# Attention values in two fp16 pieces with a power-of-two scale per head, in place of three bf16 pieces

**Profiler page.** How to read it: one execution, slowest core, us unless ns; L and a number is a source line. 1 busy time by engine, 2 the same in 40 slices (tenths; PEclk the granted TensorE clock), 3 DMA queues, 4 the chain that set the end, 5 groups by cost and what they waited for, 6 DMA issues and landing times.

```text
span 649.1 us, 13550 instructions
## 1 busy us (share of the span) xinstructions
PE 622.9 (96%) x4815; PEld 571.4 (88%) x4815; DVE 444.3 (68%) x893; ACT 368.2 (57%) x767; POOL 280.2 (43%) x242
## 2 busy tenths in 40 slices
PE   8999999999999999999899999986999999999994
PEld 5899999999999999888789899876898988998993
DVE  4788888888888888437887776762655536555620
ACT  2688888888888888613223323222564435544530
POOL 4657676767878786517635312010012010120111
PEclk8999999999999999989999999997999999999998
DMA  6777676777677742009400000007887465775300
GB/s 152 203 177 195 164 196 168 207 182 189 168 203 172 189 119 70 1 1 331 142 18 32 16 16 33 18 33 269 285 261 230 138 197 197 254 234 202 129 23 14
DMA packets 49448, 94.58 MB, mean 146 GB/s; under 512 B 10718, under 2 KB 17118, under 8 KB 49376
## 3 DMA queue, kind: packets, MB, share of 16 engines
q1 hardware_dynamic: 46496, 87.31, 46.5%
q0 software_dynamic: 2880, 6.31, 2.6%
HBM read 55.81 MB, written 18.91 MB: 115 GB/s over the span
## 4 chain that ended last, share of the span: by engine, by line
PE 43%; DVE 6%; issue 2%; DMA 1%; ACT 1%; POOL 0%; ACTq 0%; DVEq 0%; POOLq 0%; SPq 0%
PE eh_ps L1575 15%; PE ey_ps L1615 14%; PE one_ps L1230 6%; PE h_ps L136 5%; PE ext_ps L1568 1%; PE lnt_ps L144 1%; DMA x_sorted<-x,r_place 1%; DVE ln L122 1%; DVE lnt_lo L1165 1%; DVE z L106 1%; DVE neg_top L91 1%; DVE r_ranked L1130 0%; DMA x_t<-x_sorted 0%; DVE stats L109 0%; POOL out L1412 0%
## 5 line engine op out<-in xcount | busy, mean ns | idle before, releaser
L635 DVE TENSOR_TENSOR p_lo<-lnt_ps,p_hi 128x384 f16<-128x384 f32 x192 | 104.0, 550 | 21.3 <-ACT p_hi L502 19.6
L502 ACT ACTIVATE p_hi<-lnt_ps 128x384 f16<-128x384 f32 x192 | 91.7, 489 | 32.4 <-PE lnt_ps L754 31.3
L630 DVE TENSOR_REDUCE neg_max<-h_ps 128x1 f32<-128x768 f32 x96 | 91.3, 952 | 18.9 <-PE h_ps L743 18.9
L1412 POOL DMA_INDIRECT out<-x_t,info x24 | 26.7, 1112 | 175.6 <-ACT x_t L1421 130.8
L767 PE MATMUL one_ps<-v_cut,p_hi 128*128 128x192 bf16 x576 | 95.4, 246 | 0.7 <-ACT pv_sb L502 0.7
L754 PE MATMUL lnt_ps<-consts,p_exp 128*128 128x128 f32 x576 | 91.5, 278 | 1.4 <-DVE p_lo L635 0.2
L743 PE MATMUL h_ps<-KK,QQ 128*128 128x384 f32 x384 | 90.6, 358 | 0.7 <-DMA KK<-mask_rows 0.7
L526 ACT ACTIVATE p_exp<-h_ps,neg_max 128x768 f32<-128x768 f32 x96 | 86.6, 902 | 5.9 <-DVE neg_max L630 5.9
L770 PE MATMUL one_ps<-v_cut,p_lo 128*128 128x128 bf16 x576 | 79.5, 219 | 0.0
L754 PEld LDWEIGHTS lnt_ps<-consts,p_exp 128*128 128x128 f32 x576 | 68.6, 146 | 11.8 <-issue 3.9
L743 PEld LDWEIGHTS h_ps<-KK,QQ 128*128 128x128 f32 x384 | 62.5, 190 | 0.9 <-issue 0.9
(11 more groups left out here) (227 smaller groups left out, 1612.4 us busy)
## 6 DMA issues: line engine op xcount, KB each, us to landing
w_raw<-in_w SPq DMA_DIRECT2D x40, 512.0 KB, 4.7
x_t<-in_w SPq DMA_DIRECT2D x24, 512.0 KB, 4.1
x_sorted<-empty_row SPq DMA_DIRECT2D x24, 257.0 KB, 5.6
QQ<-qk_hi SPq DMA_DIRECT2D x32, 192.0 KB, 3.3
KK<-qk_hi SPq DMA_DIRECT2D x32, 192.0 KB, 3.8
x_t<-x_sorted SPq DMA_DIRECT2D x24, 256.0 KB, 4.8
qk<-in_qT SPq DMA_DIRECT2D x16, 192.0 KB, 5.0
qk<-in_kT SPq DMA_DIRECT2D x16, 192.0 KB, 5.2
```

The source lines that it names most:

```text
L502: return nc.scalar.activation(out, in_, ACT.Copy, **kw)
L630: V.tensor_reduce(neg_max[:, g % PB:g % PB + 1], both(s_ps[g % 2]), AX.XY, ALU.max, negate=True).then_inc(max_done, 1)
L635: V.tensor_tensor(p_lo[g % PB][:, TH * i:TH * (i + 1), :], t_ps[i][:, 0:HALF].rearrange("p (k q) -> p k q", q=P), p_hi[g % PB][:, TH * i:T ...
```

**Old kernel.**

| what | before |
|---|---|
| time, median of 3 runs | 652.28 us (652.23 to 653.59) |
| the profiled execution's own time | 650.86 us |
| its span in the profile | 649.1 us |
| mean granted TensorE clock | 0.981 |
| busy: TensorE | 622.9 us, 96% |
| busy: VectorE | 444.3 us, 68% |
| busy: ScalarE | 368.2 us, 57% |
| busy: GpSimd | 280.2 us, 43% |
| p_hi copies on ScalarE (x192) | 91.7 us |
| p_lo subtractions on VectorE (x192) | 104.0 us |
| p_hi x v matmuls, 192 columns (x576) | 95.4 us, mean 246 ns |
| p_lo x v matmuls, 128 columns (x576) | 79.5 us, mean 219 ns |

**Task.**

```python
# q, k, v: (2, 8, 768, 64) float32; centroids: (8, 16, 64)
mask = q_assign[:, :, :, None] == k_assign[:, :, None, :]
scores = scale * np.matmul(q, k.transpose(0, 1, 3, 2))
scores = np.where(mask, scores, -1000000000.0)
scores = scores - np.max(scores, axis=-1, keepdims=True)
attn = np.exp(scores)
attn = attn / (np.sum(attn, axis=-1, keepdims=True) + 1e-09)
attn_out = np.matmul(attn, v)
# then x = attn_out as (1536, 512) rows:
# _moe_ref (x @ w_in, softmax gate, layer norm, @ w_out), _moe2_ref (8 experts)
```

**Modification.** v is multiplied by a power of two per head, then cut into an fp16 high part and an fp16 rest, 128 columns in all. The scale comes from a sum of magnitudes: ScalarE sums |v| along each row of the head, a one-column matmul with a constant matrix sums over the rows, VectorE keeps the exponent of the result and inverts it, GpSimd scales v with it and multiplies the reciprocal of the denominator by the inverse scale. The p_hi matmul has 128 columns instead of 192, the p_lo matmul 64 instead of 128, and the copy out of PSUM 128 instead of 192. GpSimd has three operations for v instead of four, and two wide ones and a small one for the output instead of three wide ones. The load of v stands ahead of the mask's move in the queue, and the first head's cut comes later on GpSimd.

```diff
--- before.py
+++ after.py
@@ -159,6 +159,9 @@
     LAG = 2
     PB = 4
     PX = 3
+    VS = 4
+    SHRINK, ROOM = 2.0 ** -17, 2.0 ** 3
+    LEAST = 2.0 ** -80
     AWAKE = (17, 5, 18, 40)
     SCALE = float(D) ** -0.5
     FF, DM = a["w_in"].shape[1], a["w_out"].shape[1]
@@ -178,8 +181,13 @@
         QQ = [sb(f"QQ{s}", [P, 2, S], F32R) for s in range(2)]
         KK = [sb(f"KK{s}", [P, 2, S], F32R) for s in range(2)]
         v_raw = [sb(f"v_raw{s}", [P, T, D], F32) for s in range(2)]
-        v_cut = [sb(f"v_cut{s}", [P, T, 3 * D], BF16) for s in range(2)]
-        v_rest = sb("v_rest", [P, T, D], F32)
+        v_cut = [sb(f"v_cut{s}", [P, T, 2 * D], F16) for s in range(2)]
+        v_abs = sb("v_abs", [P, T, D], F32)
+        v_top = sb("v_top", [P, 2], F32)
+        v_most = sb("v_most", [P, 1], F32)
+        v_unit = sb("v_unit", [P, VS], F32)
+        v_scale = sb("v_scale", [P, VS], F32)
+        v_mean = sb("v_mean", [P, P], F32)
         p_exp = [sb(f"p_exp{i}", [P, S], F32) for i in range(PX)]
         p_hi = [sb(f"p_hi{i}", [P, T, P], F16) for i in range(PB)]
         p_lo = [sb(f"p_lo{i}", [P, T, P], F16) for i in range(PB)]
@@ -187,7 +195,7 @@
         denom = [sb(f"denom{s}", [P, T, 2], F32) for s in range(2)]
         total = [sb(f"total{s}", [P, T], F32) for s in range(2)]
         recip = [sb(f"recip{s}", [P, T], F32) for s in range(2)]
-        pv_sb = [sb(f"pv_sb{s}", [P, T, 3 * D], F32) for s in range(2)]
+        pv_sb = [sb(f"pv_sb{s}", [P, T, 2 * D], F32) for s in range(2)]
         x_rows = [sb(f"x_rows{s}", [P, T, 2 * D], F32) for s in range(2)]
         lg_max = sb("lg_max", [P, 2 * T], F32)
         lg_eq = sb("lg_eq", [P, 2 * T, C], F32)
@@ -211,6 +219,7 @@
         t_ps = [start.lnt_ps[:, i, :] for i in range(2)]
         pv_ps, misc = (start.one_ps[:, i, :] for i in range(2))
         misc16 = misc[:, :].bitcast(BF16)
+        unit_ps = misc[:, HALF:HALF + 1]
         fold_ps = pv_ps[:, 0:FC * E].rearrange("p (f e) -> p f e", e=E)
         first_e, first_z = (dense_raw[r][:, :].rearrange("p (b n) -> p b n", n=512) for r in range(2))
         first_ln = dense_raw[0][:, :].rearrange("p (c t) -> p c t", t=P)
@@ -235,13 +244,14 @@
         q_scaled, hi_cut, lo_cut = sem("q_scaled"), sem("hi_cut"), sem("lo_cut")
         lg_full, pick, oht_full, mask_out = sem("lg_full"), sem("pick"), sem("oht_full"), sem("mask_out")
         v_step, dense_step = sem("v_step"), sem("dense_step")
+        mean_set, v_topped, unit_full, unit_step = sem("mean_set"), sem("v_topped"), sem("unit_full"), sem("unit_step")
         s_full, max_done, exp_done, t_full, hi_done, lo_done = (
             sem("s_full"), sem("max_done"), sem("exp_done"), sem("t_full"), sem("p_hi_done"), sem("p_lo_done"))
         pv_full, pv_out, inverse, norm_step, xt_full, xt_out = (
             sem("pv_full"), sem("pv_out"), sem("inverse"), sem("norm_step"), sem("xt_full"), sem("xt_out"))
 
         block = ctx.enter_context(nc.Block())
-        PICK, NORM, V_STEP = 6, 3, 4
+        PICK, NORM, V_STEP = 6, 2, 3
         assert HEADS == 2 * PIECES
         SLOT_TILES = x2_dram.shape[0] // P
         EMPTY = -(-SLOT_TILES // (HEADS - 4))
@@ -315,7 +325,7 @@
             def load_v(h):
                 s = h % 2
                 if h >= 2:
-                    sp.wait_ge(v_step, V_STEP * (h - 2) + 2)
+                    sp.wait_ge(v_step, V_STEP * (h - 1))
                 sp.dma_start(v_raw[s][:, :, :], v_rows[h]).then_inc(v_in[s], 16)
 
             def move_hi(h):
@@ -370,9 +380,9 @@
             load_qk(2)
             move_hi(1)
             move_lo(1)
+            load_v(1)
             sp.wait_ge(cleared, 3)
             move_mask(1)
-            load_v(1)
             sp.dma_start(g_col[:, :], a["g_ln"]).then_inc(g_in, 16)
             sp.dma_start(w_gate[:, :, :], a["w_gate"].rearrange("(c p) e -> p c e", p=P)).then_inc(gate_in, 16)
             for j in range(2):
@@ -384,8 +394,8 @@
                 if h + 2 < HEADS:
                     move_hi(h + 2)
                     move_lo(h + 2)
+                    load_v(h + 2)
                     move_mask(h + 2)
-                    load_v(h + 2)
                 if h % 2 == 1 and (h + 3) // 2 < PIECES:
                     load_dense((h + 3) // 2)
                 if h >= 4 and h % 2 == 0 and (h - 4) // 2 < OWN:
@@ -418,31 +428,28 @@
 
             def cut_v(h):
                 s = h % 2
-                k = V_STEP * h
-                lo, hi, mid = (v_cut[s][:, :, D * i:D * (i + 1)] for i in range(3))
-                pool.wait_ge(v_in[s], 16 * (h // 2 + 1))
+                hi, lo = (v_cut[s][:, :, D * i:D * (i + 1)] for i in range(2))
+                scale = v_scale[:, h % VS:h % VS + 1]
+                pool.wait_ge(unit_step, 3 * (h + 1))
                 if h >= 2:
                     pool.wait_ge(pv_full, T * (h - 1))
+                Gp.tensor_scalar(v_raw[s][:, :, :], v_raw[s][:, :, :], scale, None, ALU.mult).then_inc(v_step, 1)
+                pool.wait_ge(v_step, V_STEP * h + 1)
                 Gp.tensor_copy(hi, v_raw[s][:, :, :]).then_inc(v_step, 1)
-                pool.wait_ge(v_step, k + 1)
-                Gp.tensor_tensor(v_rest[:, :, :], v_raw[s][:, :, :], hi, ALU.subtract).then_inc(v_step, 1)
-                pool.wait_ge(v_step, k + 2)
-                Gp.tensor_copy(mid, v_rest[:, :, :]).then_inc(v_step, 1)
-                pool.wait_ge(v_step, k + 3)
-                Gp.tensor_tensor(lo, v_rest[:, :, :], mid, ALU.subtract).then_inc(v_step, 1)
-                pool.wait_ge(v_step, k + 4)
+                pool.wait_ge(v_step, V_STEP * h + 2)
+                Gp.tensor_tensor(lo, v_raw[s][:, :, :], hi, ALU.subtract).then_inc(v_step, 1)
 
             def normalise(h):
                 s = h % 2
                 n = h // 2
                 mine = x_rows[n % 2][:, :, s * D:(s + 1) * D]
-                part = [pv_sb[s][:, :, D * i:D * (i + 1)] for i in range(3)]
+                part = [pv_sb[s][:, :, D * i:D * (i + 1)] for i in range(2)]
                 pool.wait_ge(pv_out, T * (h + 1))
                 pool.wait_ge(inverse, 2 * h + 2)
-                Gp.tensor_tensor(part[0], part[0], part[2], ALU.add).then_inc(norm_step, 1)
+                Gp.tensor_scalar(recip[s][:, :], recip[s][:, :], v_unit[:, h % VS:h % VS + 1], None,
+                                 ALU.mult)
+                Gp.tensor_tensor(part[0], part[0], part[1], ALU.add).then_inc(norm_step, 1)
                 pool.wait_ge(norm_step, NORM * h + 1)
-                Gp.tensor_tensor(part[0], part[0], part[1], ALU.add).then_inc(norm_step, 1)
-                pool.wait_ge(norm_step, NORM * h + 2)
                 if n >= 2 and s == 0:
                     pool.wait_ge(xt_full, 2 * (n - 1))
                 Gp.tensor_tensor(mine, part[0], recip[s][:, :].unsqueeze(2).to_broadcast([P, T, D]),
@@ -468,15 +475,16 @@
                                  ALU.subtract).then_inc(dense_step, 1)
 
             Gp.memset(one_hot[:, :, :, :], 0.0).then_inc(one_hot_set, 1)
+            Gp.memset(v_mean[:, :], ROOM).then_inc(mean_set, 1)
             cut_low(0)
             scale_q(1)
             cut_low(1)
-            cut_v(0)
             Gp.memset(empty_row[:, :], 0.0).then_inc(empty_set, 1)
             pool.wait_ge(empty_set, 1)
             Gp.iota(empty_row[:, DM:DM + 1].bitcast(I32), pattern=[[0, 1]], base=NO_TOKEN,
                     channel_multiplier=0).then_inc(empty_set, 1)
             scale_q(2)
+            cut_v(0)
             for h in range(HEADS):
                 if h + 2 < HEADS:
                     cut_low(h + 2)
@@ -510,6 +518,14 @@
                 act.wait_ge(qk_in[s], 32 * (h // 2 + 1))
                 copy(qk_hi[:, :], qk[s][:, :]).then_inc(hi_cut, 1)
 
+            def sum_v(h):
+                s = h % 2
+                act.wait_ge(v_in[s], 16 * (h // 2 + 1))
+                if h >= 2:
+                    act.wait_ge(unit_full, h - 1)
+                nc.scalar.activation(v_abs[:, :, :], v_raw[s][:, :, :], ACT.Abs, scale=SHRINK,
+                                     accum_out=v_top[:, s:s + 1]).then_inc(v_topped, 1)
+
             def mask_rows_out(h):
                 act.wait_ge(oht_full, h + 1)
                 if h >= 1:
@@ -539,7 +555,7 @@
                 act.wait_ge(pv_full, g + 1)
                 if h >= 2 and t == 0:
                     act.wait_ge(norm_step, NORM * (h - 1))
-                copy(pv_sb[h % 2][:, t, :], pv_ps[:, 0:3 * D]).then_inc(pv_out, 1)
+                copy(pv_sb[h % 2][:, t, :], pv_ps[:, 0:2 * D]).then_inc(pv_out, 1)
 
             def x_out(n, i):
                 act.wait_ge(xt_full, 2 * n + i + 1)
@@ -556,6 +572,7 @@
                 ins = copy(cn2[:, D * i:D * (i + 1)], cn[:, :], scale=cstat[:, 5:6])
             ins.then_inc(cent_sq, 1)
             cut_high(1)
+            sum_v(0)
             mask_rows_out(0)
             for g, h, t, real in steps():
                 if real:
@@ -566,6 +583,8 @@
                     weighted_out(g - LAG)
```

(33 more changed lines are left out.)

**Predicted.** It took TensorE to bound the kernel, though not by much: 17 us off the value matmuls, less the new one-column matmuls, leaves 15 us; with a third let go, 10 us, so 642 us, range 633 to 650.

**After the run.** New time over old: 1.0404, so slower.

| what | before | after |
|---|---|---|
| time, median | 652.53 us (652.23 to 653.59, 4 runs) | 679.04 us (676.49 to 682.36, 4 runs) |
| ratio to before | | 1.0404, 95% interval 1.0376 to 1.0432 |
| span of the profiled execution | 649.1 us | 675.6 us |
| mean granted TensorE clock | 0.981 | 0.961 |

The change made the kernel 26.5 us slower; I had forecast 642 us.

What follows compares the result with a forecast made beforehand.

Steps and rivals of the forecast that it cites:

- GpSimd loses work and does not matter: On GpSimd, per head: the change takes work off it, so it was given no effect on the time.
- Columns: 0.03 us off a pair, 15 us net: TensorE's value matmuls: 0.03 us off each of 576 pairs, 17 us, less 16 one-column matmuls at roughly 0.15: 15 us.
- ScalarE up to 14.2, VectorE up to 14.6 us per head, a third of the gain goes: Added sum and chain fill ScalarE and VectorE nearly to TensorE's 14.7 us per head; 10 us of gain left.
- The way in which I could have been wrong, as I put it: Sum and chain fall whole into the transpose loop: 1.5 us per head, 24 us against 15, near 660; slower at all 0.10.

**Why the prediction was wrong.**

I had predicted 642 us, faster than before; the changed kernel took 679.0 us against 652.5. The collision described next accounts for 28.6 of the 37.0 us between the two. Without it the changed kernel takes 650.4 us, and the 8.4 us from 642 to there are the price of finding the scale, which I had set too low.

**Main cause.** The 26.5 us lost are not the price of any work that was added. VectorE writes the one-hot rows, which mark the cluster of each query and key, with a pair of operations per head that read two SBUF tensors each. The pair fell behind the start of GpSimd's scaling of q (64 partitions). In every second head a weight subtraction of 1024 columns follows the scaling, and VectorE was held out until the subtraction ended: 3.96 us for the pair instead of 1.0 to 1.1. That the hold began before the subtraction's own record is inferred below. TensorE and ScalarE each waited 3.0 us or more, six times over, and TensorE's granted clock over the 50 us windows from 50 to 250 us was 0.97, 1.00, 0.93 and 0.90, where it had been 1.00 throughout. With one wait on GpSimd that keeps the subtraction behind the pair, the changed kernel takes 650.4 us instead of 679.0: the collision costs 28.6 us. TensorE's six waits of 3.0 to 3.1 us and a last one of 1.0 make 19.4 us of that; how the rest is shared between the lower clock and the steps that follow a stall is not shown.

**The sum of the parts.** Narrower matmuls alone: 652.8 to 638.4, that is -14.4 us. The changed kernel without finding the scale, and with the wait: 636.4, another -2.0. Finding the scale: 636.4 to 650.4, +14.0. The collision: +28.6. Together +26.2, measured +26.5. The terms are steps along one row of kernels, so they have to add up, and they depend on their order: with the collision left in, finding the scale costs 8.8 us (670.2 to 679.0), and without the scale the collision costs 33.8 (636.4 to 670.2).

**The step that failed: "GpSimd loses work and does not matter".** It matters because it loses work. From the start of its cut of q and k to the start of its scaling of q GpSimd took 8.0 us per head before and 6.9 after, 1.1 us less. From the same start VectorE's pair came at 7.2 us before and 7.7 after, 0.5 us later, because the finding of the scale stands ahead of it (7.0 with that left out). The pair had come 0.8 us ahead of the scaling; now it came 0.77 us behind. GpSimd's part is enough by itself: without the finding of the scale the pair still came 0.26 us behind the scaling's start and took 4.45 us. And in the kernel before with narrower matmuls, one GpSimd addition of 384 columns less, with nothing of the scale in it, took the time from 638.4 to 673.7 us.

**"Columns: 0.03 us off a pair, 15 us net".** I had taken a 64-column matmul with its own weights to cost nearly as much as a 128-column one. The total was right (14.4 us), by luck, the term was not: a pair of value matmuls went from 0.14 to 0.08 to 0.09 us, so the 64-column matmul costs by its columns and the loading of its weights hides behind it. TensorE had about 0.054 x 576 = 31 us less, an estimate from these distances; half of that was not gained, and the kernel with the narrower matmuls alone has ScalarE and VectorE 46.0 and 45.7 of 50 us busy (44.3 and 44.0 before).

**"ScalarE up to 14.2, VectorE up to 14.6 us per head, a third of the gain goes".** The kind of cost was right and the size too small: finding the scale takes 14 us, nearly all of the gain of 16.4, where I had allowed 5 us, and 2 for the one-column matmuls. ScalarE's sum is worth 6.3 us of it: without it the kernel of 650.4 us takes 644.1. VectorE's chain, which I took for the tightest, is worth 0.7 when it alone is taken out (649.7), which the spread of the runs does not tell from nothing. How the rest is shared between the one-column matmul, VectorE's wait for it and the chain stays open.

**The way in which I could have been wrong, as I put it:** ScalarE's sum and VectorE's chain fall whole into the loop of transpose, p_hi and p_lo, near 660 us. It had the direction, but named the wrong cause. With that work taken out and the collision left in, the kernel still took 670.2 us.

**Could it have been read from the trace before?** Partly. The pair took 1.0 to 1.1 us there, and 0.43 at the start of the kernel: it was already waiting for a GpSimd operation. The Trainium skill states the rule on the page "SBUF — State Buffer": by the section "Who interferes with whom", a VectorE instruction with two SBUF inputs contends with a GpSimd instruction that reads SBUF, and by the section "Terms" the port pair they share is held for the full instruction while the other is fully blocked. The traces agree as to the pair and the subtraction. As to the scaling they agree only at its very start: where a wait or an operation with one tensor followed it, a pair that came 0.26 us behind its start took 0.84 us, one at 0.42 us took 0.68, and one at 0.75 us took 0.41, as when alone, so a scaling of 2.12 us held VectorE for its first 0.7 us and not for the whole instruction.

**The early start.** No record shows it: the subtraction's record begins at 160.59, the pair was held from 159.26. It rests on two kernels and on the even heads. With a wait between scaling and subtraction, which moved the subtraction's record by 0.09 us, the pair took 0.42 us and the kernel 651.5. With the scaling done on all 128 partitions (and its factor read from a column) and no wait, the pair took 0.43 us and the kernel 651.9. In the first even heads a copy of 1024 columns (1.03 us) follows directly behind the scaling of 64 partitions, and there the pair ended 1.36 us behind the scaling's start whether it came 0.26 or 0.76 us behind it; where the scaling had 128 partitions it ended at 1.18. A held pair ends 0.28 us behind what holds it, so by this estimate the copy held it until about 1.08 us behind the scaling's start, which is the copy's own length, though the copy's record begins only at 2.1. The Trainium skill has the mechanism on the page "GPSIMD Engine Reference", section "2.1 Instruction dispatch": each of the eight cores serves its own 16 partitions and starts the next instruction as soon as its share is done. The runs agree with it; that it is the idle half and not the constant factor that lets the next operation begin early is argued from it, not shown by a run of its own.

**What to carry to other kernels.**

Before costing a change on an engine "with slack", list which of its operations can hold out an engine on the path, and compare their starts, not their busy shares: here 1.1 us less on GpSimd and 0.5 us more ahead of VectorE's pair cost 28.6 us. A GpSimd operation on 64 partitions that was followed without a wait by a long one on 128 let the long one begin early; order such a pair with a wait, or place the long one behind the VectorE operation that it could shut out. A group whose mean moves (574 to 1163 ns) though the diff does not touch it is the place to look first.

**What the runs showed of the hardware.**

- A pair of VectorE operations of 0.25 us each took up to 4.53 us against a 2.33 us GpSimd subtraction behind a 2.12 us scaling: it waited from 0.19 us behind the scaling's start to the subtraction's end.
- The same pair, come 0.7 to 0.8 us behind the scaling's start, took 0.60 us where a GpSimd copy of 1024 columns followed the scaling, and 0.42 us where an operation with one tensor and a column of factors did.
- A scaling on 64 partitions with a wait or an operation with one tensor behind it let the pair end 1.10 us behind its start, whether the pair came 0.26, 0.42 or 0.65 us behind it: it held VectorE for about its first 0.7 us.
- 128 and 64 columns in turn, each with a weight load of its own, ran at 0.08 to 0.09 us per pair at granted clock 1.00.
- With stalls of about 3 us in every second head the granted clock of four 50 us windows was 0.97, 1.00, 0.93 and 0.90; with the stalls gone it was 1.00 in all four.
